# Writing the first head pair's doubled rows by DMA instead of copying them on VectorE

## The edit

Each transfer of the first pair's rows and ends now writes both places. Its source names every row of 64 elements twice, by a dimension of size 2 with step 0. The six copies on VectorE, their semaphores and their function calls are gone, and the turns on TensorE wait for the transfers themselves. The order of the turns, the high and the low parts stays.

```diff
+        def into_both(rows):
+
+            return rows.unsqueeze(len(rows.shape) - 1).to_broadcast([*rows.shape[:-1], 2, D])
+
...
-                sp.dma_start(first_in[:, 2 * a, :, 0, :], first_rows_of(q_pairs, a)).then_inc(first_head[0][a], 16)
+                sp.dma_start(first_in[:, 2 * a, :, :, :], into_both(first_rows_of(q_pairs, a))).then_inc(first_head[0][a], 16)
                 for x, src in enumerate((q_pairs, k_pairs)):
-                    sp.dma_start(first_ends[x * HALF:(x + 1) * HALF, a, 0, :], tail_rows(src, 0)[:, a, :]
+                    sp.dma_start(first_ends[x * HALF:(x + 1) * HALF, a, :, :], into_both(tail_rows(src, 0)[:, a, :])
                                  ).then_inc(first_tails[a], 16)
...
             def turn_first(x, a):
-                pe.wait_ge(first_twice[a], x + 1)
+                pe.wait_ge(first_head[x][a], 16)
...
             def turn_first_ends(a):
-                pe.wait_ge(first_twice[a], 3)
+                pe.wait_ge(first_tails[a], 32)
...
-            twice_rows(0, 0)
-            twice_rows(1, 0)
-            twice_ends(0)
-            twice_rows(0, 1)
-            twice_rows(1, 1)
             split_first(0)
-            twice_ends(1)
             split_first(1)
...
-                act.dma_start(first_in[:, 2 * a + 1, :, 0, :], first_rows_of(k_pairs, a)).then_inc(first_head[1][a], 16)
+                act.dma_start(first_in[:, 2 * a + 1, :, :, :], into_both(first_rows_of(k_pairs, a))).then_inc(first_head[1][a], 16)
```

More of the change, by code:

```diff
@@ L245, in attention_moe_mlp @@
         first_tails = [sem(f"first_tails{a}") for a in range(2)]
-        first_twice = [sem(f"first_twice{a}") for a in range(2)]
         first_trans = [sem(f"first_trans{a}") for a in range(2)]
```

## The computation

```python
# q, k, v: (4, 8, 576, 64)   tau: scalar   x: (2304, 512)
def _attn_ref(q, k, v, tau):
    scale = 1.0 / np.sqrt(q.shape[-1])
    scores = scale * np.matmul(q, k.transpose(0, 1, 3, 2))
    thresh = np.max(scores, axis=-1, keepdims=True) - tau
    scores = np.where(scores >= thresh, scores, -1000000000.0)
    scores = scores - np.max(scores, axis=-1, keepdims=True)
    attn = np.exp(scores)
    attn = attn / (np.sum(attn, axis=-1, keepdims=True) + 1e-09)
    return np.matmul(attn, v).astype(np.float32)

def reference(q, k, v, tau, moe_*, moe2_*):
    attn_out = _attn_ref(q, k, v, tau)
    x = np.ascontiguousarray(attn_out.transpose(0, 2, 1, 3)).reshape(2304, 512)
    x = _moe_ref(x, ...)      # each row through its best expert: relu(x @ w1[e]) @ w2[e], times its gate
    return _moe2_ref(x, ...)  # h = x @ w_in; (h - tanh(h)) @ w_out
```

## Where the time went without the edit

| what | before |
|---|---|
| median of three runs | 1068.58 us |
| the profiled execution, its own time | 1068.46 us |
| its span in the trace | 1066.7 us |
| busy TensorE matmul / VectorE / ScalarE / GpSimd | 97% / 65% / 44% / 70% |
| DMA packets, bytes | 98183, 109.42 MB |
| mean granted TensorE clock | 0.989 |

### One profiled run, no edit

One profiled execution on the slowest core, in us unless ns is written; L12 is line 12 of the kernel. 1 busy time (PEld: TensorE's weight loads), 2 busy tenths in 40 slices (PEclk: granted clock), 3 DMA queues, 4 the chain that ended last, 5 costly groups with the idle time before them and its releaser, 6 DMA issues.

```text
span 1066.7 us, 18515 instructions
## 1 busy us (share of the span) xinstructions
PE 1031.3 (97%) x5928; PEld 875.1 (82%) x5929; DVE 697.1 (65%) x1530; ACT 471.3 (44%) x945; POOL 743.5 (70%) x634
## 2 busy tenths in 40 slices
PE   7999999999986899999999999999999999999997
PEld 5777777777765788888888888999999999999995
DVE  7888888888874122322333227987877777778775
ACT  6877778777761122222222233434343333333432
POOL 5665757667515948876999505888878787787785
PEclk9999999999997999999999999999999999999999
DMA  5555665655614735453665511010100100100000
GB/s 133 131 133 145 174 154 132 177 146 134 174 46 170 270 123 180 140 197 128 199 217 204 197 48 42 1 31 20 37 4 30 31 10 21 30 30 1 11 21 29
DMA packets 98183, 109.42 MB, mean 103 GB/s; under 512 B 62592, under 2 KB 62592, under 8 KB 97600
## 3 DMA queue, kind: packets, MB, share of 16 engines
q1 hardware_dynamic: 86880, 85.40, 27.5%
q10 hardware_dynamic: 8112, 12.88, 3.6%
q0 software_dynamic: 3120, 10.24, 2.5%
HBM read 67.42 MB, written 27.32 MB: 89 GB/s over the span
## 4 chain that ended last, share of the span: by engine, by line
PE 92%; DVE 2%; POOL 2%; issue 1%; DMA 1%; ACT 1%; POOLq 0%; ACTq 0%; DVEq 0%
PE ps L1156 19%; PE ps L1171 18%; PE ps L1137 13%; PE ps L1115 11%; PE ps L912 8%; PE ps L976 7%; PE ps L951 6%; PE ps L1005 2%; PE ps L1125 2%; PE ps L887 2%; POOL x_sorted L795 2%; PE ps L962 1%; PE ps L1099 1%; PE ps L1147 1%; DMA pT_a<-in_q_dram 0%
## 5 line engine op out<-in xcount | busy, mean ns | idle before, releaser
L834 POOL TENSOR_SCALAR x_sb<-h_sq 128x384 f32<-128x384 f32 x96 | 148.5, 1547 | 8.1
L1137 PE MATMUL ps<-ring,hT 128*128 x600 | 144.8, 398 | 3.7 <-DVE hT L1468 3.6
L1115 PE MATMUL ps<-ring,xT 128*128 x600 | 142.8, 394 | 0.8 <-DVE xT L1468 0.8
L647 POOL TENSOR_TENSOR ring<-x_sb,ring 128x2048 fp32r<-128x2048 f32 x30 | 138.0, 4601 | 2.5
L1137 PEld LDWEIGHTS ps<-ring,hT 128*128 128x128 f32 x600 | 112.0, 190 | 26.8 <-issue 4.2
L1115 PEld LDWEIGHTS ps<-ring,xT 128*128 128x128 f32 x600 | 111.1, 189 | 22.8 <-issue 1.0
L831 POOL TENSOR_SCALAR poly<-h_sq 128x384 f32<-128x384 f32 x96 | 58.1, 605 | 100.6 <-ACT h_sq L1760 93.4
L1232 DVE TENSOR_REDUCE neg_max<-ps 128x1 f32<-128x576 f32 x144 | 107.1, 753 | 25.0 <-PE ps L912 24.0
L1246 DVE SCALAR_TENSOR_TENSOR probs<-ps,thresh,probs 128x576 f32<-128x576 f32 x144 | 115.7, 812 | 4.0 <-ACT probs L1603 0.5
L912 PE MATMUL ps<-k_hl,q_dup 128*128 128x288 f32 (+1 forms) x640 | 116.1, 312 | 2.1 <-DVE probs L1246 1.6
L833 POOL TENSOR_TENSOR poly<-poly,h_sq 128x384 f32<-128x384 f32 x96 | 104.3, 1087 | 8.0
(11 more groups left out here) (188 smaller groups left out, 1784.0 us busy)
## 6 DMA issues: line engine op xcount, KB each, us to landing
x_sb<-in_moe_w_dram SPq DMA_DIRECT2D x26, 1024.0 KB, 6.1
q_dup<-q_dup SPq DMA_DIRECT2D x30, 288.0 KB, 3.1
y_ranked<-y_sb ACTq DMA_DIRECT2D x25, 256.5 KB, 3.2
x_sorted<-y_sb SPq DMA_DIRECT2D x12, 514.0 KB, 4.3
xs<-x_sorted ACTq DMA_DIRECT2D x22, 257.0 KB, 2.8
k_hl<-k_low SPq DMA_DIRECT2D x30, 160.0 KB, 2.5
v_in<-in_v_dram SPq DMA_DIRECT2D x32, 128.0 KB, 2.5
raw_early<-in_moe_w_dram SPq DMA_DIRECT2D x16, 256.0 KB, 3.2
```

Of the source, the lines that this page charges most:

```text
L647: pool.tensor_tensor(ring[:, low:low + CHUNK], raw, ring[:, high:high + CHUNK].bitcast(F32), ALU.subtract).then_inc(w_ready, 1)
L834: pool.tensor_scalar(is_large[:, b, :], h_sq[:, b, :], T_SQ, None, ALU.is_ge).then_inc(large_ready, 1)
L1115: mm = pe.matmul(psS[:, 0, n, :], xT[:, px, c * P:(c + 1) * P], ring[:, bass.ds(lo + (pw * SLOT + c * F + n * 512), 512)], start=(c == 0 a ...
L1137: mm = pe.matmul(psO[:, 0, :], hT[:, px, c * P:(c + 1) * P], ring[:, bass.ds(lo + (pw * SLOT + DC * F + c * DM), DM)], start=(c == 0 and p ...
```

## On the chip

The edit hardly moved the run time (+0.23%).

| what | before | after |
|---|---|---|
| median | 1068.35 us (13 runs) | 1070.68 us (13 runs, 1069.91 to 1071.43) |
| ratio | | 1.0023, 95% interval 1.0014 to 1.0031 |
| the profiled execution, its own time | 1068.46 us | 1070.74 us |
| its span in the trace | 1066.7 us | 1068.9 us |
| start of the first row maximum | 10.69 us | 13.35 us |

The change made the kernel 2.3 us slower. The first row maximum is the landmark used from here on: it is the first step that reads the scores of the first pair, and the whole opening lies before it.

A forecast was written before the change was run, and what follows sets the result against it. The prediction took the opening before the first scores as bound by later landings on full DMA engines, partly offset by removed copies: +0.3 us on 1068.58 us gave 1068.9 us, range 1067.7 to 1069.8 us.

The forecast's parts named there:

- the landing of the last rows: Opening: 110 KB moved by 3.15 us, the remaining 1040 KB take some 3.9 us at 268 GB/s, landing near 7.3 us.
- The landing of head 0's q: Opening: 256 KB more, shared with k, or 0.95 us; lands near 5.1 us, its turn starting 0.4 us later than 4.70 us.
- What the missing copies give back: Before the first scores: 0.55 us ahead of the turns and a 0.20 us copy, about 0.7 us if data landed as before.
- the last copy of 0.20 us: VectorE copy directly before head 1's first low part; its removal gives back part of the later start of head 1's high part.
- The path behind the landing: Once head 0 is turned, ScalarE and VectorE work almost without a gap until head 1's low parts are done.
- a shift of this clock: TensorE's clock: only its shift, or one of later transfers, could bring more than 0.2% (2.1 us); slower by over 0.2%: 5%.
- The size of the sum: Start of the scores 0.2 to 0.6 us later in sum; +0.3 us taken on 1068.58 us.
- a late start of head 1 of 0.6 us: Head 1's high part on ScalarE, begun at 7.78 us before, was to begin near 8.4 us.
- all that follows moves with the start: Rest of the kernel: everything after the scores' start moves with its delay of 0.2 to 0.6 us.

## Review

### Why the prediction was wrong

The forecast was 1068.9 us (1067.7 to 1069.8), no change that counts; it came to 1070.68 us, 2.3 us and 0.23% slower. The direction was right, and so was the mechanism up to the landing of the data; the size of the delay was not, and neither was the path behind the landing.

- **Main cause.** (Heads 0 and 1 are the first pair; its opening ends with the first row maximum, the first step that reads its scores.) The transfers that write every row twice put 576 KB, in 2304 packets of 256 bytes, into the opening, when the DMA engines were already full. Head 1's q, the last rows in line, landed at 9.20 us instead of 5.9 us. ScalarE's high part of head 1, its first step behind TensorE's turns (transposes), moved from 7.78 to 10.40 us and the first row maximum from 10.69 to 13.35 us. Doubled for head 0 alone that q landed at 7.83 us, for head 1 alone at 7.34 us: the delays of 1.9 and 1.4 us add up to the 3.3 us of both. That the bytes do it, and not only the small packets, shows with packets of 1024 bytes: written once, the same q was copied at 5.26 us, written twice at 7.65 us.
- **The step that failed** is the landing of the last rows, put at 7.3 us by dividing the bytes by the peak rate, 268 GB/s. It was 1.9 us later. Three parts of that can be read off. The peak did not last: from 4.9 to 8.4 us, with the engines still full, they moved 198 to 219 GB/s. With the next pair's loads held back, so that only these transfers ran, their bytes were through at about 8.2 us instead of the 7.05 us by the peak rate: 1.15 us. (About 0.1 us of it is the forecast's mixing of KB of 1024 bytes with GB of 10^9.) In that run the landing came at 8.77 us, 0.57 us behind the bytes, where the forecast left 0.25 us: 0.3 us. And with the next pair's loads running beside them, as the kernel has it, the landing was 9.20 us: 0.43 us. Even the short stretch of before, 3.15 to 4.9 us, had moved only 242 GB/s in the mean; 268 GB/s were two of its five slices.
- **The landing of head 0's q** was put at 5.1 us and came at 4.9 us. This was nearly right: the doubled kernel moved 255 to 286 GB/s in its first full slices, and this term costs only 0.3 us ahead of the first turn.
- **What the missing copies give back.** Their price was right: with single writes and no copies at all the first row maximum came at 10.1 us, 0.6 us earlier, against the 0.7 us read off the rows. The forecast also subtracted the last copy of 0.20 us from the late start, and that did not come through. With the copy gone and VectorE idle, head 1's low part did begin 0.72 us behind the start of the high part where it had been 1.26 us. But from the high part to the first row maximum it is 2.91 us before and 2.95 us after: what VectorE gave back, TensorE took.
- **The path behind the landing** was put on ScalarE and VectorE. In the kernel after it ran on TensorE: turns of head 1, four idle turns (0.85 us of the chain), scores, and the first row maximum waited 0.40 us for them. TensorE was at half pace there. The trace's first clock entry at full speed is at 8.09 us before and at 13.31 us after, and the four idle turns took 1.06 us in place of 0.60 us. The forecast named a shift of this clock only in passing, as something that could bring more; here it came with the late transfers. It is not the main cause: with the rows written twice in runs of 1024 bytes the clock was full from 9.04 us on, and the first row maximum was still 1.7 us late. A changed kernel without the four idle turns was not run.
- **The size of the sum.** The forecast had a late start of head 1 of 0.6 us and took half of it off as a middle way. It was 2.6 us, and nothing came off.
- **That all that follows moves with the start** was right for this change: the delay is 2.66 us at the first row maximum, 2.7 us at the last one at 309.6 us, and 2.3 us in the time. It is no exact rule. Rows written twice in runs of 1024 bytes delayed the first row maximum by 1.7 us and the median by 2.8 us; the executions of the kernel before alone lie between 1066.78 and 1069.16 us.
- **What was ruled out.** The doubled source itself is not slow: with transfers of the same size and packets from distinct rows the last q was turned at 9.11 us and the first row maximum came at 13.21 us. Another order of issue alone did not help: with both q ahead of the ends, head 1's q landed at about 7.4 us, but the ends of head 0 came only at 9.3 us, TensorE waited for them, and the time was 1071.56 us. Whether that order pays when TensorE turns head 1's q first was not tested. Larger packets help but do not save the idea: in runs of 1024 bytes the engines reached 336 GB/s in the middle of the stretch, and writing the rows twice that way still took 1071.16 us, against 1068.28 us when written once.

What stays open: why the rate of 256-byte packets falls from about 270 to 215 GB/s after some 1.4 us of full load, and how much of the 2.3 us would be left with TensorE's clock as early as before.

### What to carry to other kernels

Moving a copy to the DMA engines does not make it cheaper when they are the full resource of that stretch: 0.6 us of copies on the path were traded for a landing 3.3 us later, of which 2.66 us reached the first row maximum. Cost a transfer by the landing of the last tensor in line, and take that from a measured landing plus the added bytes at the rate of a long full stretch, with what is issued behind it counted in; the highest slice of a short burst is too good. With 5.9 us as the old landing and 576 KB at 215 GB/s, 2.7 us, one gets 8.6 us and with the next pair's share of 0.43 us 9.1 us, against 9.20 us measured. The rate and the share are taken from these same runs, so this is a check of the sum and no test. For one head doubled (288 KB, 1.4 us) it gives 7.3 us without a share; measured were 7.34 us for head 1 and 7.83 us for head 0.

Then ask which engine the last tensor makes wait. TensorE, kept waiting, was also at full clock 5.2 us later, and idle turns that had cost nothing before lay on the path.

### What the runs showed of the hardware

- Where both heads' rows were written twice in 256-byte packets, the transfers ran at 254 to 286 GB/s for the first four full slices (1.4 us) and mostly at 205 to 220 GB/s from then on, whether the source named rows twice or once. Runs of 1024 bytes written twice reached 339 to 373 GB/s in the middle of their stretch.
- Later transfers slow earlier ones: holding the second pair's loads back brought the landing of head 1's q from 9.20 to 8.77 us. The Trainium skill ("DMA: Bandwidth & Descriptors", Issuing engines are not separate DMA queues) says that transfers from all issuing engines run on the same 16 DMA engines and interleave; the trace agrees for those of SyncE and ScalarE: with the change head 1's q, issued by SyncE, took 6.3 us to land in place of 3.1 us, and head 1's k, issued by ScalarE, 6.0 us in place of 3.7 us.
- Issuing is not free of the load either: the issue of one 32 KB transfer on SyncE took 1.42 us in the kernel after, beside 0.64 us before. With the rows in runs of 1024 bytes written twice, nearly the same bytes in fewer packets, it took 0.63 us.
- TensorE's clock: 128x128 float32 turns started 0.21 us apart up to the trace's first clock entry (full speed, 2.4 GHz) and 0.11 us apart behind it. That entry is at 8.09 us in the kernel before, 13.31 us with the change, 8.24 us with head 1 alone doubled and 12.64 us with head 0 alone doubled. With head 1 alone TensorE worked from 4.70 us on almost as steadily as before; with the change and with head 0 alone it waited for transfers several times.
- Fourteen idle turns of TensorE from 1.66 to 4.70 us were followed by the full clock at 5.11 us in one execution and at 7.55 us in another; the eight real turns behind them took 1.27 us and 1.97 us. Why the two differ is not in the rows.
